# Waits and steps reordered in a fused attention, mixture and mixture-two kernel: PE's wait for a head's split, ScalarE's weight split, and a chunk's first result block

**Profiler page.** One profiled execution on the slowest core, in us unless ns is written; L12 is line 12 of the kernel. 1 busy time (PEld: TensorE's weight loads), 2 busy tenths in 40 slices (PEclk: granted clock), 3 DMA queues, 4 the chain that ended last, 5 costly groups with the idle time before them and its releaser, 6 DMA issues.

```text
span 623.9 us, 10322 instructions
## 1 busy us (share of the span) xinstructions
PE 614.5 (98%) x3361; PEld 536.2 (86%) x3361; DVE 448.1 (72%) x845; ACT 395.8 (63%) x734; POOL 206.7 (33%) x189
## 2 busy tenths in 40 slices
PE   8999999999999999999999999999999999999998
PEld 6999999999999987888888888888888888888886
DVE  6889898989888968976565555676666676756562
ACT  8988888989888866664454444565555355545452
POOL 8458779798777520000000000000000032323330
PEclk9999999999999999999999999999999999999999
DMA  7577878767776322320000000021110023232421
GB/s 205 153 186 186 200 181 207 175 156 185 199 191 159 82 74 79 102 85 18 0 1 0 1 1 1 17 51 50 52 52 17 1 67 101 55 99 52 81 71 51
DMA packets 48548, 56.83 MB, mean 91 GB/s; under 512 B 29896, under 2 KB 33152, under 8 KB 48512
## 3 DMA queue, kind: packets, MB, share of 16 engines
q1 hardware_dynamic: 48224, 56.32, 35.4%
q10 hardware_dynamic: 288, 0.06, 0.1%
HBM read 25.29 MB, written 3.19 MB: 46 GB/s over the span
## 4 chain that ended last, share of the span: by engine, by line
PE 84%; POOL 4%; DMA 3%; issue 3%; SPq 3%; DVE 2%; ACT 1%; DVEq 0%; POOLq 0%; ACTq 0%
PE out L1467 11%; PE h L393 10%; PE acc L1274 7%; PE acc L1276 7%; PE acc L1275 7%; PE h L374 7%; PE h L376 7%; PE h L375 7%; PE probs_t L1017 7%; PE pv_out L1043 6%; PE scores L985 6%; DMA moved<-pv_sb 3%; SPq L482 2%; POOL qk_lo L607 1%; DVE held L865 1%
## 5 line engine op out<-in xcount | busy, mean ns | idle before, releaser
L871 DVE TENSOR_TENSOR pt_lo<-probs_t,pt_hi 128x512 fp32r<-128x512 f32 x144 | 94.2, 681 | 26.6 <-ACT pt_hi L733 26.6
L1319 POOL TENSOR_TENSOR st<-st 128x1 f32<-128x1 f32 x12 | 10.0, 833 | 283.4 <-DVE st L1414 283.4
L1151 ACT ACTIVATE u_sb<-h 128x512 f32<-128x512 f32 x48 | 28.7, 598 | 112.6 <-PE h L376 112.6
L733 ACT ACTIVATE pt_hi<-probs_t 128x512 fp32r<-128x512 f32 x144 | 80.3, 595 | 27.2 <-PE probs_t L1017 27.2
L865 DVE TENSOR_SCALAR_CACHE_REDUCE held<-scores 128x768 f32<-128x768 f32 x96 | 90.6, 945 | 1.6 <-PE scores L985 1.6
L714 ACT ACTIVATE probs<-held,nmax 128x768 f32<-128x768 f32 x96 | 89.9, 937 | 1.4 <-DVE held L865 1.0
L1043 PE MATMUL pv_out<-pt_hi,v_hl 128*128 128x256 f32 x288 | 75.4, 297 | 0.1
L1017 PE MATMUL probs_t<-id_sb,probs 128*128 128x128 f32 x576 | 71.4, 273 | 4.0 <-POOL qk_lo L607 3.5
L1017 PEld LDWEIGHTS probs_t<-id_sb,probs 128*128 128x128 f32 x576 | 64.8, 140 | 8.8 <-issue 6.9
L1043 PE MATMUL pv_out<-pt_lo,v_hl 128*128 128x256 f32 x288 | 71.4, 282 | 0.0
L1229 DVE TENSOR_SCALAR u_sb<-u_sb 128x512 f32<-128x512 f32 x48 | 20.5, 427 | 66.6 <-ACT u_sb L1151 66.6
(11 more groups left out here) (145 smaller groups left out, 1499.9 us busy)
## 6 DMA issues: line engine op xcount, KB each, us to landing
w_raw<-in_w SPq DMA_DIRECT2D x16, 512.0 KB, 4.5
qk_raw<-in_qk_t SPq DMA_DIRECT2D x15, 384.0 KB, 4.7
q_hh<-qk_hi SPq DMA_DIRECT2D x30, 192.0 KB, 4.5
w_raw<-in_w SPq DMA_DIRECT2D x16, 256.0 KB, 2.6
v_raw<-in_v SPq DMA_DIRECT2D x16, 192.0 KB, 3.8
moved<-pv_sb SPq DMA_DIRECT2D x16, 192.0 KB, 4.3
inv_all<-inv_rows SPq DMA_DIRECT2D x16, 192.0 KB, 4.5
out<-osb SPq DMA_DIRECT2D x12, 256.0 KB, 2.0
```

Source lines behind the costliest of these rows:

```text
L733: nc.scalar.activation(blocks(pt_hi, jj, g), bankful(g), ACT.Copy).then_inc(s_ph[g], 1)
L871: nc.vector.tensor_tensor(blocks(pt_lo, jj, g), bankful(g), blocks(pt_hi, jj, g), ALU.subtract).then_inc(s_pl[g], 1)
```

**Old kernel.**

| what | value |
|---|---|
| time, median of 3 | 626.68 us (625.34 to 626.88) |
| the profiled execution: its time, its span | 626.08 us, 623.9 us |
| PE busy | 614.5 us, 98% |
| VectorE, ScalarE, GpSimd busy | 448.1 (72%), 395.8 (63%), 206.7 us (33%) |
| granted clock of TensorE | 0.999 |
| 20 to 120 us (attention): PE, VectorE, ScalarE, GpSimd busy | 98.43, 88.47, 87.87, 70.32 us of 100 |
| 120 to 220 us (attention): the same | 97.96, 88.49, 86.09, 78.11 us of 100 |
| 242 to 408 us (mixture one): PE busy | all of 166 us |
| 408 to 420 us (start of the third chunk): PE busy | 11.89 us of 12 |
| PE, start to start with nothing awaited | transpose 0.11, pv 0.12, score or hash sum 0.175, mixture 0.227 us |

**Computes.**

```python
# q, k, v: (2, 8, 768, 64); proj: (64, 6)
q_bits, k_bits = (q @ proj > 0), (k @ proj > 0)      # per row, 6 bits -> a bucket number
mask = q_bucket[:, :, :, None] == k_bucket[:, :, None, :]
scores = np.where(mask, scale * q @ k.T, -1e9)
attn = exp(scores - max); attn /= attn.sum + 1e-9
x = (attn @ v)            # -> x of (1536 tokens, 512)

h = x @ w_in              # mixture one: w_in (512, 2048), w_out (2048, 512)
g = h * tanh(log1p(exp(min(h, 20))))
x = g @ w_out

h = x @ w_in2             # mixture two: (512, 1024), (1024, 512)
solu = h * softmax(h)
out = ((solu - mu) / sqrt(var + 1e-6) * g_ln) @ w_out2
```

**Change tried.** Six edits of order; no arithmetic is added or taken away.

- GpSimd waits for both of VectorE's first mark rows (`s_mk0` at 2) before it begins the split of head 1.
- The product with v, `pv`, is cut into three parts of 4 matmuls where it had two of 6.
- In group p = 1 PE no longer waits for the split of head i + 2 ahead of its transposes, but behind them and behind two of the three parts of `pv`, right ahead of `bit_sums`; in head 0 behind all three. So `bit_sums` also starts 2 matmuls later.
- In mixture one, at step 2 only, ScalarE makes `g_hi` of step 0 ahead of the first weight split of this stage, where it came behind it.
- At the third step of chunks two and three VectorE makes block 0 of `x_lo` ahead of its two products of that step; the other three blocks stay behind them.
- `x2_lo` takes the range of blocks as an argument.

```diff
--- before.py
+++ after.py
@@ -311,8 +311,8 @@
             for d in range(KT):
                 nc.scalar.activation(xs(x_hi, c, d), like(pa[d], c), ACT.Copy).then_inc(s_x2h, 1)
 
-        def x2_lo(dve, c):
-            for d in range(KT):
+        def x2_lo(dve, c, blocks):
+            for d in blocks:
                 dve.wait_ge(s_x2h, KT * c + d + 1)
                 nc.vector.tensor_tensor(xs(x_lo, c, d), like(pa[d], c), xs(x_hi, c, d),
                                         ALU.subtract).then_inc(s_x2l, 1)
@@ -672,6 +672,8 @@
                 nc.gpsimd.tensor_copy(q_lm[0:DH, 0, 0:HALF], qk_lo[0:DH, 0, 0:HALF]).then_inc(s_first, 1)
                 pool.wait_ge(s_first, 2)
                 pool.wait_ge(s_first_a, 3)
+
+                pool.wait_ge(s_mk0, 2)
                 split_qk(1, 1, 0)
                 split_v(0, 0, 0)
 
@@ -1020,14 +1022,14 @@
                         elif (odd, kt) == (0, 5):
                             last.then_inc(s_te, 1)
 
-                def pv(t, jj, half):
+                def pv(t, jj, third):
 
                     if jj < 0:
                         t, jj = t - 1, jj + 2 * QT
                     g, i, s, gg = pair_of(t, jj), 2 * t + jj // QT, jj // QT, (jj // 2) % 2
                     if not exists(g, NQ // 2):
                         return
-                    if half == 0:
+                    if third == 0:
                         upto(s_pe, pe, g)
                         if isinstance(g, int) and g == 0:
 
@@ -1035,7 +1037,7 @@
                         for k in range(3):
                             pe.wait_ge(s_pl[k], g + 1)
                         pe.wait_ge(s_vl, i + 1)
-                    for kt in range(3 * half, 3 * half + 3):
+                    for kt in range(2 * third, 2 * third + 2):
                         w = v_hl[:, s, kt].rearrange("p a d -> p (a d)")
                         for part_ in (pt_hi, pt_lo):
                             first = kt == 0 and part_ is pt_hi
@@ -1043,7 +1045,7 @@
                             last = nc.tensor.matmul(po[:, :], w,
                                                     part_[:, gg, kt].rearrange("p c q -> p (c q)"),
                                                     start=first, stop=fin)
-                    if half == 1:
+                    if third == 2:
                         last.then_inc(s_pv, 1)
 
                 def keep_warm(count):
@@ -1084,24 +1086,29 @@
 
                                 pe.wait_ge(s_max, NQ)
                                 up(pe, 0)
-                            if p == 1 and exists(i + 2, NHEAD):
-
-                                if first_head:
-                                    pe.wait_ge(c_both, 3)
-                                pe.wait_ge(s_lo, i + 3)
                             transposes(t, jj, i + 3 if p == 2 else 0)
                             pv(t, jj - 2, 0)
                             if first_head and p == 1:
                                 pv(t, jj - 2, 1)
+                                pv(t, jj - 2, 2)
+                            elif p == 1:
+                                pv(t, jj - 2, 1)
                             if p == 1:
+
+                                if first_head:
+                                    pe.wait_ge(c_both, 3)
+                                if exists(i + 2, NHEAD):
+                                    pe.wait_ge(s_lo, i + 3)
                                 for half in range(2):
                                     bit_sums(i + 2, h, half, pair_of(t, jj))
+                            else:
+                                pv(t, jj - 2, 1)
                             if not (first_head and p == 1):
-                                pv(t, jj - 2, 1)
+                                pv(t, jj - 2, 2)
                 attention_loop(pe, body)
                 up(pe, 1)
-                for half in range(2):
-                    pv(NPAIR - 1, 2 * QT - 2, half)
+                for third in range(3):
+                    pv(NPAIR - 1, 2 * QT - 2, third)
                 up(pe, 2)
 
 
@@ -1157,7 +1164,7 @@
                     if m == 5:
                         act.wait_ge(s_xm, NPAIR)
                         nc.scalar.activation(x_of(x_hi, NPAIR - 1), x_f32[:], ACT.Copy).then_inc(s_xh, 1)
-                    if c == 0:
+                    if c == 0 and m != 2:
                         split_hi(f + LEAD)
                     if c == NCH - 1:
                         split2_hi(f)
@@ -1167,6 +1174,9 @@
                         upto(s_o, act, k - 1)
                         nc.scalar.activation(g_hi[:, k % 2], g_sb32[:, k % 3],
                                              ACT.Copy).then_inc(s_gh, 1)
+                    if m == 2:
+
+                        split_hi(f + LEAD)
                     if 1 <= m <= M:
                         k = m - 1
                         act.wait_ge(s_u, k + 1)
@@ -1245,6 +1255,9 @@
                         split_lo(f + LEAD)
                     if c == NCH - 1:
                         split2_lo(f)
+                    if m >= NF and f == 2 and m < M:
+
+                        x2_lo(dve, c - 1, range(1))
                     if m < M:
                         dve.wait_ge(s_u, m + 1)
                         nc.vector.tensor_tensor(g_sb32[:, m % 3], ph[m % 4][:, 0:CH], u_sb[:, m % 2],
@@ -1256,7 +1269,7 @@
                         nc.vector.tensor_tensor(g_sb32[:, k % 3], g_sb32[:, k % 3], r_sb[:, k % 2],
                                                 ALU.mult).then_inc(s_g, 1)
                     if m >= NF and f == 2 and m < M:
-                        x2_lo(dve, c - 1)
+                        x2_lo(dve, c - 1, range(1, KT))
 
             @block.tensor
             def _(pe):
@@ -1436,7 +1449,7 @@
                     product(t)
                     stats(t)
                     if t == 0:
-                        x2_lo(dve, NCH - 1)
+                        x2_lo(dve, NCH - 1, range(KT))
                     if t >= 1:
                         y_lo(t - 1)
                     norm(t)
```

**Effect.**

| | before | after |
|---|---|---|
| time, median | 626.32 us (625.34 to 626.88, 4 runs) | 618.79 us (618.52 to 619.22, 4 runs) |
| the profiled execution: its time, its span | 626.08 us, 623.9 us | 619.22 us, 617.2 us |
| PE busy | 614.5 us, 98% | 611.9 us, 99% |
| PE busy in 20 to 120 and 120 to 220 us | 98.43 and 97.96 us | 100.00 and 99.96 us |

A forecast was written before the change was run, and what follows sets the result against it. PE, busy 98% of the span, was taken to set the end. Gains of 4.5 + 0.4 + 1.0 + 0.3 + 0.4 = 6.6 us, less 0.5, gave 6.1 us and 620.6 us, range 618.9 to 622.9.

The forecast's parts named there:

- the 0.3 us at the start: At the start PE waits 0.4 us for VectorE's mark rows, slow beside GpSimd's scaling; 0.3 us of that should come back.
- That a stop costs more than the idle time printed: PE's waits for `qk_lo` ahead of the transposes: 3.5 us printed in six waits, true loss about 4.5 us.
- That 12 transposes and 8 products ahead of the wait are more than any lateness: In attention, the moved wait stands behind 12 transposes and 8 matmuls, about 2.3 us of work, so it should vanish.
- The hash sums' 0.1 us in each head, 1.0 us in all: First two hash sums start 0.27 us apart, not 0.175; two matmuls later that loss should go, 14 times 0.1, said 1.0 us.
- 0.4 us from head 0: Head 0 has a similar stop on PE, about 0.6 us by the chain, of which 0.4 us was counted as gain.
- Mixture one, 0.4 us: First `down` loses about 0.3 us to `g_lo` behind the weight split, chunk three's about 0.2; together 0.4 us gained.
- 0.5 us off for other engines as the next limit: 0.5 us taken off the summed gain for places where ScalarE or VectorE become the next limit.
- The way to the other side: Later hash sums delay ScalarE and VectorE for the next group, 0.45 us in 14 heads, 6.3 us: 626.8 us; given little.

**Why the forecast of a faster kernel held, and why the gain was larger.**

The change was forecast to take 6.1 us off and come to 620.6 us, between 618.9 and 622.9. It took off 7.4 us (6.3 to 8.5). The median of its runs is 618.79 us, a tenth of a microsecond below that range; the ratio, 0.9882, times the 626.68 us from which the forecast started is 619.3 us, just within it. Direction and main mechanism held; the gain was sized too low, and one smaller step, the 0.3 us at the start, failed.

**The main cause: PE no longer waits for GpSimd's split ahead of the transposes.** With only this wait moved behind the transposes and half of the products with v, the kernel took 620.68 us against 627.29 us before it on the same chip: 6.6 us, of the 8.2 us that the whole change gained there. With only the hash sums 2 matmuls later and the wait where it was, it took 625.88 us against 626.18 us, no measurable gain. With the wait moved over only 6 of the 12 transposes it gained 5.1 us, and stops of 0.9 us in all were left in its trace.

Why it was a stop can be read from the chain of the kernel before (start us, us, what), ahead of the transposes at 43.80:

```profile
31.86 5.71 DMA moved<-pv_sb
...
37.82 1.81 POOL x_f L624
...
39.73 1.14 POOL qk_raw L602
...
40.92 0.83 POOL qk_hi L605
...
41.83 1.85 POOL qk_lo L607
...
43.80 1.52 PE probs_t L1017 x12
```

GpSimd works in order: it first adds the halves of an older head's output, and for one of them waits until a transfer has moved it, and only then splits the head that is wanted next. PE had been ready for the transposes at 42.92. But they don't read the split; the hash sums do, 2 us later. In the kernel before the split ended 0.12 to 0.14 us ahead of these transposes in ten heads and 0.10 us ahead in head 0, of the 14 heads that make hash sums. So it was the split that let PE go on in eleven of them, even where the loss was small. With the change it ends as late as 1.2 us after they have begun, in head 0 1.9 us, and always at least 0.8 us ahead of the hash sums.

Point by point:

- *That a stop costs more than the idle time printed.* Right, and it matters: the waits view showed 3.5 us in six waits; by distances of starts it was 4.9 us in eight places. I had counted 4.5 us. A stop also made the transposes behind it up to 0.05 us longer, 0.5 us in all, which was in no term.
- *That 12 transposes and 8 products ahead of the wait are more than any lateness, so that it vanishes.* Right: no wait for the split is left in any kernel with the wait there, nor behind 12 transposes and 6 products.
- *The hash sums' 0.1 us in each head, 1.0 us in all.* The forecast's own product, 14 times 0.1, is 1.4 us; it took 1.0 without a reason. It was 1.3 us in the trace, from 13 heads, as head 0 had no such loss. But the sum took it as a gain by itself, and it isn't one: made alone it was worth 0.3 us, too little to be told from none, since PE then stood longer at the wait (5.6 us where it had lost 4.9). It pays only with the wait gone.
- *0.3 us at the start from VectorE's mark rows, 0.4 us from head 0.* This step failed in its first half. The slow mark row became fast, 0.47 instead of 0.95 us. But GpSimd's work on head 1 then began 1.4 us later, and PE stood near 20 us ahead of that head's first scores, 0.63 to 0.82 us idle, in all three traces with GpSimd's wait and in none of the five without. Without GpSimd's wait the kernel took 619.04 us, with it 619.07 us. What I left out is what the engine held back had to deliver next; the profile doesn't name the transfer that ended this stop. Head 0's part came: with only PE's wait moved, the stretch from the first scores to those near 24 us took 16.50 us, from 17.10 us: 0.6 us where 0.4 was counted.
- *Mixture one, 0.4 us.* The traces show 0.35 us at the first `down` and 0.1 to 0.2 us at chunk three; the times with and without these edits, 619.07 and 619.21 us, can't be told apart.
- *0.5 us off for other engines as the next limit.* Four small losses of 0.09 to 0.15 us came up among the scores, 0.5 us, which is that size. In a second trace of the same kernel there were three, 0.7 us, the largest (0.4 us) behind a wait for VectorE to read a score bank. VectorE was busy 91% of the time from 20 to 220 us after, from 88%.
- *The way to the other side, that later hash sums make ScalarE and VectorE late by 0.45 us in each head.* It did not occur in that form: in the head at 56 us the step from products to scores takes its usual time, and PE is busy 100.00 of the 100 us from 20 to 120 us. A trace of it is there: without GpSimd's wait, and again without the two mixture edits, PE lost 0.5 us near 46 us, waiting for the marks made from the hash sums. That was one head in each of these two traces, and none in the two of the whole change.

The terms that were too small are those of attention. It gave 6.3 us in the traces where 5.5 us less the 0.5 taken off were forecast: 0.4 us more from the stops, 0.3 more from the hash sums, and 0.5 from shorter transposes, which no term had. That the difference of the medians, 7.5 us, is 0.8 us above that of the two traced executions' spans, 6.7 us, is partly the start: PE's first scores began at 7.00 us in the trace before and at 7.72 us in the trace after, and in the six other traces at 6.72 to 7.26 us. The rest is within the spread of single executions, 0.7 to 2.0 us, and stays open.

**What to carry to other kernels.**

Put a wait right ahead of the instruction that reads the data, not at the head of the group that holds it: where a late engine delivers once a head, work that doesn't need the data hides the lateness. Here 12 transposes and 6 products, about 2 us, hid all of it, and 6 transposes, 0.65 us, all but 0.9 of 4.9 us. Price a stop by the distance of starts on the waiting engine less the usual distance, and look also for groups that the late engine releases with no visible idle time. Savings ahead of such a meeting point can't be added up: one that leaves the wait in place may give nothing (0.3 of 1.3 us here), and one that holds back another engine comes back where that engine's next result is wanted.

**What the runs showed of the hardware that was not expected.**

The first score-sized matmuls on PE stand 0.32 us apart in some executions for longer than in others, with the same instructions ahead; behind that they stand 0.175 us apart. The column of the granted clock prints 1.00 for these stretches, but the records behind it have no entry ahead of a first one at the full level (2.4 GHz), and this one starts where the distance falls: at 5.13 us in the kernel before, at 6.91 and 5.66 us in the two traces of the whole change. Over the eight traces it starts at 4.20, 4.67, 4.79, 5.13, 5.42, 5.66, 5.91 and 6.91 us, and PE's first scores come in the same order, at 6.72, 6.87, 6.92, 7.00, 7.05, 7.19, 7.26 and 7.72 us. So the time at which the clock rises, which differs between executions of one kernel, moved the first scores by up to 1.0 us, as much as several edits of this change are worth. That the lower level stood ahead of it is read from the distances alone. The Trainium skill says, in "TensorE: Matmul & The Clock Gate", Part 1, that the number of slow matmuls at a kernel's start differs from run to run; these traces agree: in two executions of one kernel the matmuls stood 0.32 us apart until 5.62 us and until past 6.19 us.

VectorE's second mark row, 12 x 384 elements, took 0.47 us where GpSimd waited, and 0.95 us in the kernel before, where it began at 7.28 us, while GpSimd scaled 128 x 768 elements from 7.01 to 8.02 us. The first mark row, begun at 6.78 us ahead of that, took 0.47 us beside it. GpSimd's scaling took 1.01 us there and 0.91 us where it had waited. The Trainium skill, "SBUF — State Buffer", section "SBUF: two separate sides", says that a GpSimd operation and certain VectorE operations lock each other out of a shared pair of ports for a whole instruction. That the mark row ended only at 8.23 us, behind GpSimd's end, and was 0.47 us long where GpSimd waited, is in line with it; no run here separates this from other causes.
